# Attention and two MLPs on one core: order of the six passes that run before the MLP, its norms, its clips and its weight loads

## The diff under test

- In slots 0 to 5 TensorE transposes the first head's weights of pair n-1 before it does the memory product and the norms of pair n, and no longer waits for the norms of pair n-1 to be read.
- The norms take three matmuls instead of six: the sums of keys of both heads are two columns (zeros in the other head's rows), loaded once for all six pairs, and they land in bank 1.
- The matmuls on zeros start on a smaller memset (8 of 128 columns), go on with 6 of 448; 5 such matmuls after scores(1) are taken out.
- ScalarE clips the queries of pairs 4 and 5 (before: 4 alone). VectorE's weighting and adding of pair 3 in slot 5 goes to GpSimd.
- Weight loads of units 2 and 3 go from ScalarE's queue in slot 5 to the end of SyncE's slot 5; a few splits on ScalarE and VectorE's sum of the values change place.
- In slots 8 and 9 (`LEFT`) ScalarE copies both heads' memory products, where VectorE copied one. In slots 7 and 8 GpSimd does its low part of the features before the MLP unit's.

```diff
-Z_AT = 896
+NORM_BANK = 1
...
-LEAST_ON_SCALAR = 4
+LEFT = PAIRS + 2
+
+LEAST_ON_SCALAR = (4, 5)
...
+        norm_cols = At[:, NORM_BANK, NORM_COLS:NORM_COLS + 2 * len(NORM_TILES)]
...
@@ -380,12 +384,13 @@
                     sp.wait_ge(phi_done, n)
                     sp.wait_ge(q_lo, split_before(n))
                     sp.wait_ge(k_lo, split_before(n))
-                rows, end = (short, long)[a][pair(n)], Q_AT[a] + QL[a] + (n < OPENING)
+                rows, end = (short, long)[a][pair(n)], Q_AT[a] + QL[a]
                 if n == 0:
                     sp.dma_start(raw[:, MEM_AT[0]:end], rows[:, MEM_AT[0] - FROM[0]:]).then_inc(qkm_in[0], 16)
                     sp.dma_start(keys(raw, 0), rows[:, 0:KEYS_IN[0]]).then_inc(first_keys, 16)
-                else:
-                    sp.dma_start(raw_place(n)[:, FROM[a]:end], rows[:, 0:end - FROM[a]]).then_inc(qkm_in[odd(n)], 16)
+                    sp.dma_start(raw[:, 0:2 * OPENING], sums).then_inc(key_sums, 16)
+                else:
+                    sp.dma_start(raw_place(n)[:, FROM[a]:end], rows).then_inc(qkm_in[odd(n)], 16)
 
             def load_v(n):
...
@@ -396,7 +401,7 @@
 
                 w = QL[part(n)] // D
                 sp.wait_ge(mem_out, n + 1)
-                after(sp, mem_left, n - PAIRS + 1)
+                after(sp, mem_left, n - LEFT + 1)
                 after(sp, rn_sum, n)
                 sp.dma_start(rn[0:D, 6:6 + w], mem_place(n)[D:D + 1, 0, 0:w * D].rearrange("o (p i) -> o p i", p=D)).then_inc(n_cut, 16)
...
@@ -473,6 +478,10 @@
                 send_sums(front)
                 if last is not None:
                     store_tail(last)
+                if n == OPENING - 1:
+                    load_second(0, 2)
+                    load_first(0, 3)
+                    load_second(0, 3)
 
             def load_first(s, u):
...
@@ -583,7 +592,7 @@
                     last.then_inc(mem_done, 1)
                     for outer in (True, False):
                         if not outer:
-                            pe.wait_ge(mem_left, n - PAIRS + 1)
+                            after(pe, mem_left, n - LEFT + 1)
                             pe.wait_ge(mem_out, n + 1)
                         for q0, width, col, _, _ in TILES[1]:
...
@@ -608,21 +617,16 @@
 
             def norms(n):
 
-                pe.wait_ge(norm_zero, 1)
-                after(pe, x_sum, values_before(n - 1))
+                pe.wait_ge(key_sums, 16)
                 after(pe, norm_in, n)
                 for i, (q0, count) in enumerate(NORM_TILES):
-                    for h in range(2):
-                        r = slice(D * h, D * h + D)
-                        last = pe.matmul(At[0:count, 2 + h, NORM_COLS + i:NORM_COLS + i + 1], phi[r, q0:q0 + count],
-                                         raw_place(n)[r, Z_AT:Z_AT + 1], start=True, stop=True)
+                    col = NORM_COLS + 2 * i
+                    last = pe.matmul(At[0:count, NORM_BANK, col:col + 2], phi[:, q0:q0 + count], raw[:, 2 * n:2 * n + 2], start=True, stop=True)
                 last.then_inc(norm_done, 1)
 
             def transposes(b, h, n):
                 pe.wait_ge(p_exp, tiles_before(b) + NT[part(b)] * (h + 1))
                 if h == 0:
-                    if b < OPENING:
-                        pe.wait_ge(norm_in, b + 1)
                     after(pe, x_sum, values_before(b))
                     if n >= OTHER_BANKS:
...
@@ -665,26 +669,28 @@
                                              start=(j == 0 and pt is PTh), stop=(j == len(blocks) - 1))
                     last.then_inc(pv_done, 1)
 
-            def keep_warm(times, bank):
+            def keep_warm(times, bank, cols=S - P):
 
                 for _ in range(times):
-                    pe.matmul(At[:, bank, 0:S - P], mask[:, 0:P], mask[:, 0:S - P], start=True, stop=True)
+                    pe.matmul(At[:, bank, 0:cols], mask[:, 0:P], mask[:, 0:cols], start=True, stop=True)
 
             def slot(n, k):
                 front, back, _ = stage(n)
                 if k == 0 and front is not None:
                     scores(front)
-                    if front == 1:
-                        pe.wait_ge(mem_out, 1)
-                        keep_warm(5, 1)
                 if k == 2 and front is not None and front < OTHER_BANKS:
+
+                    if back is not None:
+                        transposes(back, 0, n)
                     after(pe, pt_lo, low_before(front - 1))
                     memory(front).then_inc(mem_done, 1)
+                    norms(front)
                     if front == 0:
                         keep_warm(3, 3)
-                    norms(front)
-                if k in (3, 4) and back is not None:
-                    transposes(back, k - 3, n)
+                if k == 3 and n >= OTHER_BANKS and back is not None:
+                    transposes(back, 0, n)
+                if k == 4 and back is not None:
+                    transposes(back, 1, n)
                 if k == 5 and back is not None:
                     plain_values(back) if back < PLAIN else values(back)
...
@@ -747,8 +753,10 @@
                     last.then_inc(y_done, 1)
 
             pe.wait_ge(mask_zero, 1)
+            keep_warm(8, 3, P)
+            pe.wait_ge(mask_zero, 2)
+            keep_warm(6, 3)
             pe.wait_ge(norm_zero, 1)
-            keep_warm(8, 3)
             pe.wait_ge(consts_ready, 2)
             for g in range(G_END):
...
@@ -764,10 +772,10 @@
 
         @block.scalar
         def _(sc):
-            def exps(n, h):
+            def exps(n, h, tiles=slice(None)):
                 if h == 0:
                     after(sc, rn_sum, n)
-                for i, (_, width, _, at, col) in enumerate(TILES[part(n)]):
+                for i, (_, width, _, at, col) in list(enumerate(TILES[part(n)]))[tiles]:
                     p = prob[:, n % 2, h, at:at + width]
                     sc.wait_ge(max_done, tiles_before(n) + NT[part(n)] * h + i + 1)
...
@@ -790,7 +798,7 @@
                 if n < OPENING:
                     sc.activation(mem_place(n)[:, 0, 0:ql], At[:, 0, 0:ql], ACT.Copy).then_inc(mem_out, 1)
                 else:
-                    h = slice(part(n), 2)
+                    h = slice(1 if n >= LEFT else 0, 2)
                     sc.activation(mem_place(n)[:, h, 0:ql], memory_bank(n)[:, h, :], ACT.Copy).then_inc(mem_out, 1)
 
...
@@ -830,7 +838,7 @@
             def phi_exponent(n):
                 ql = QL[part(n)]
                 sc.wait_ge(q_min, n + 1)
-                sc.activation(phi[:, 0:ql], phi[:, 0:ql], ACT.Exp, scale=-1.0 if n == LEAST_ON_SCALAR else 1.0).then_inc(phi_exp, 1)
+                sc.activation(phi[:, 0:ql], phi[:, 0:ql], ACT.Exp, scale=-1.0 if n in LEAST_ON_SCALAR else 1.0).then_inc(phi_exp, 1)
 
             def f_high(n):
...
@@ -880,24 +888,23 @@
                     sc.wait_ge(beta_in, 16)
                     sc.wait_ge(table_in, 1)
                     sc.activation(gates[:, 1, :], gates[:, 0, :], ACT.Exp, scale=-1.0).then_inc(gates_exp, 1)
-                memory_out(front)
                 if back is not None:
                     plain_weights(back)
+                memory_out(front)
                 if n == 1:
                     load_second(1)
                 if n >= 3:
                     split_slot(n - 3)
+                if front + 1 in LEAST_ON_SCALAR:
+                    least_q(front + 1)
                 if n == OPENING - 1:
-                    load_second(2)
-                    load_first(3)
-                if front + 1 == LEAST_ON_SCALAR:
-                    least_q(front + 1)
-                if n > 0:
-                    exps(front, 0)
-                if n < OPENING - 1:
+                    exps(front, 0, slice(0, 1))
+                    split_slot(last)
+                    exps(front, 0, slice(1, None))
+                else:
+                    if n > 0:
+                        exps(front, 0)
                     phi_exponent(front + 1)
-                else:
-                    split_slot(last)
                 exps(front, 1)
                 if n == 0:
                     load_first(1)
@@ -907,12 +914,10 @@
                     split_second(0)
                 if n == 2:
                     split_first(1)
-                if n == OPENING - 2:
-                    split_first(2)
                 if n == OPENING - 1:
                     phi_exponent(front + 1)
-                    load_second(3)
                     split_second(1)
+                    split_first(2)
 
             def load_first(u):
...
@@ -1079,7 +1084,7 @@
                 if n < OPENING:
                     ve.wait_ge(norm_done, n + 1)
                     ve.tensor_scalar(rnr[:, 6:RN].rearrange("p (h i) -> p h i", h=2)[:, :, 0:len(NORM_TILES)],
-                                     At[:, 2:4, NORM_COLS:NORM_COLS + len(NORM_TILES)], 1e-6, None, ALU.add).then_inc(norm_in, 1)
```

(59 more changed lines are left out.)

## The computation

```python
a = softmax(where(causal, -1e9, q @ k.T / 8)); local = a @ v
q_p = where(q > 0, q, exp(q) - 1) + 1
mem_out = (q_p @ M_prev) / (q_p @ z_prev + 1e-6)
g = sigmoid(beta)                                # per head
x = g * mem_out + (1 - g) * local                # -> (2304, 512)
h = x @ w_in                                     # (512, 2048)
x = where(h >= 1, h, where(h <= -1, 0, (h + 1)**2 / 4)) @ w_out
h = x @ w2_in
out = maximum(0.01 * h, h) @ w2_out
```

## Baseline

| | |
|---|---|
| median of 3 runs | 1002.87 us (1001.17 to 1003.42) |
| profiled execution | 1002.58 us, its span 1000.8 us |
| PE / PEld busy | 99% / 87% |
| DVE / ACT / POOL busy | 45% / 51% / 43% |
| TensorE clock granted | 1.00 |
| 0 to 12 us: PE, DVE, ACT, POOL busy; DMA | 10.55, 6.19, 6.17, 1.67 us; 217 GB/s |
| 12 to 20 us | 8.00, 6.83, 6.02, 4.10 us; 280 GB/s |
| 20 to 30 us | 10.00, 6.65, 8.74, 4.23 us; 168 GB/s |
| 30 to 40 us | 9.95, 8.60, 7.21, 7.68 us; 153 GB/s |
| 40 to 50 us | 9.67, 6.70, 7.87, 2.36 us; 306 GB/s |

### Profiler output for the unedited kernel

The page is one execution under the profiler, slowest core; times in us unless marked ns, Lnnn a source line. Parts: engine busy times, 40 slices in busy tenths (PEclk is TensorE's granted clock), DMA queues, the critical chain, the costliest instruction groups (busy, mean ns, idle before and its releaser), DMA issues.

```text
span 1000.8 us, 16729 instructions
## 1 busy us (share of the span) xinstructions
PE 992.4 (99%) x6236; PEld 872.1 (87%) x6236; DVE 446.2 (45%) x1117; ACT 512.6 (51%) x1120; POOL 425.4 (43%) x375
## 2 busy tenths in 40 slices
PE   9999999999999999999999999999999999999997
PEld 6889999989999999999999998888888888888897
DVE  6788756666657656666422274112111111211111
ACT  6787776867677676767534374222222222322121
POOL 3478656564554546455422286222222222222221
PEclk9999999999999999999999999999999999999999
DMA  7762322332313324132110453002000200200010
GB/s 223 221 185 78 92 61 64 81 79 70 91 50 83 81 59 103 50 83 61 39 45 22 119 197 105 22 1 60 5 22 0 64 22 1 64 1 1 1 43 22
DMA packets 98290, 66.77 MB, mean 67 GB/s; under 512 B 74272, under 2 KB 87840, under 8 KB 98208
## 3 DMA queue, kind: packets, MB, share of 16 engines
q1 hardware_dynamic: 96896, 61.23, 22.4%
q10 hardware_dynamic: 1312, 4.46, 1.3%
HBM read 54.53 MB, written 11.07 MB: 66 GB/s over the span
## 4 chain that ended last, share of the span: by engine, by line
PE 90%; ACT 2%; POOL 2%; issue 2%; DVE 2%; DMA 1%; ACTq 0%; DVEq 0%; POOLq 0%
PE Hp L715 13%; PE Hp L716 13%; PE Hp L717 13%; PE Yp L739 7%; PE Yp L740 7%; PE Yp L745 7%; PE At L739 6%; PE At L740 6%; PE At L745 6%; PE At L636 4%; PE At L664 4%; PE At L555 3%; PE At L606 1%; ACT prob L773 1%; POOL Gl L1387 1%
## 5 line engine op out<-in xcount | busy, mean ns | idle before, releaser
L1387 POOL TENSOR_TENSOR Gl<-Gl_raw,Gh 128x512 fp32r<-128x512 f32 x144 | 192.3, 1336 | 435.9 <-ACT Gh L980 435.7
L715 PE MATMUL Hp<-Xh,WAh 128*128 128x256 f32 (+1 forms) x704 | 214.6, 305 | 0.0
L716 PE MATMUL Hp<-Xl,WAh 128*128 128x256 f32 (+1 forms) x704 | 212.7, 302 | 0.0
L717 PE MATMUL Hp<-Xh,WAl 128*128 128x256 f32 (+1 forms) x704 | 212.6, 302 | 0.0
L1221 DVE TENSOR_TENSOR Gl_raw<-Hp,Gl_raw 128x512 f32<-128x512 f32 x72 | 49.8, 692 | 297.5 <-ACT Gl_raw L972 297.5
L972 ACT ACTIVATE Gl_raw<-Hp 128x512 f32<-128x512 f32 x72 | 43.1, 598 | 230.4 <-PE Hp L717 230.4
L715 PEld LDWEIGHTS Hp<-Xh,WAh 128*128 128x128 f32 x704 | 134.0, 190 | 8.3 <-issue 0.4
L716 PEld LDWEIGHTS Hp<-Xl,WAh 128*128 128x128 f32 x704 | 134.1, 191 | 7.7
L980 ACT ACTIVATE Gh<-Gl_raw 128x512 fp32r<-128x512 f32 x144 | 90.9, 631 | 94.1 <-DVE Gl_raw L1221 52.3
L717 PEld LDWEIGHTS Hp<-Xh,WAl 128*128 128x128 f32 x704 | 134.0, 190 | 5.0
L739 PE MATMUL Yp<-WBh,Gh 128*128 128x512 f32 x320 | 132.5, 414 | 0.0
(11 more groups left out here) (159 smaller groups left out, 1936.3 us busy)
## 6 DMA issues: line engine op xcount, KB each, us to landing
raw<-long SPq DMA_DIRECT2D x16, 480.0 KB, 4.0
WAl_raw<-w_in SPq DMA_DIRECT2D x12, 512.0 KB, 4.9
WBl_raw<-w_out SPq DMA_DIRECT2D x12, 512.0 KB, 3.8
Vs_raw<-v_long SPq DMA_DIRECT2D x16, 320.0 KB, 3.6
yT_scratch<-xraw SPq DMA_DIRECT2D x36, 128.0 KB, 2.5
prob<-yT_scratch SPq DMA_DIRECT2D x9, 512.0 KB, 4.2
out<-prob SPq DMA_DIRECT2D x34, 128.0 KB, 2.2
bc<-rn_scratch SPq DMA_DIRECT2D x32, 128.0 KB, 3.3
```

The source lines that it names most:

```text
L715: pe.matmul(h, WAh[:, f, j, :], xh, start=(j == 0), stop=False)
L716: pe.matmul(h, WAh[:, f, j, :], xl, start=False, stop=False)
L717: last = pe.matmul(h, WAl[:, f, j, :], xh, start=False, stop=(j == DT - 1))
L1387: gp.tensor_tensor(Gl[:, U % 2, :], act[:, U % 2, :], Gh[:, U % 2, :].bitcast(F32), ALU.subtract).then_inc(g_lo, 1)
```

## Expected

The prediction took a loop between engines to bound slots 0 to 5 and TensorE the rest. The opening's 2.0 us and the later slots' 0.3 us, less 0.2 us for weight loads, made 1000.8 us, range 998.6 to 1003.2 us.

## On the chip

About level: a run takes 0.30% less time than it did.

The kernel takes 999.27 us (median of 7 runs, 998.39 to 1000.50) where the kernel before, beside it, takes 1002.46 us (7 runs, 1001.17 to 1003.80): 3.2 us less, a ratio of 0.9970 with a 95% interval of 0.9959 to 0.9980. In the profiled executions the span falls from 1000.8 to 997.1 us.

What follows compares the result with a forecast made beforehand.

Steps and rivals of the forecast that it cites:

- TensorE limits everything behind the opening: After 42.86 us MLP matmuls keep TensorE the limit, so time lost in the opening comes off the whole kernel nearly undiminished.
- Little else can: Whole kernel: besides time the opening loses, little else can shorten it.
- 0.3 us from the later slots: Behind the opening: GpSimd's earlier feature split helps, ScalarE's larger copies give some back; 0.3 us gained.
- Slot 3 brings 0.4 us: Opening, slot 3: 0.4 us gained.
- slot 4 0.8 us: Slot 4: earlier exponentials and no wait for VectorE's clip, less ScalarE's own clip and copies; about 0.8 us gained.
- The earlier transposes and the clip on ScalarE: Slot 4: transposes first start exponentials some 0.7 us sooner; the clip on ScalarE removes its 0.71 us idle time.
- VectorE's two operations in slot 5, 0.5 us: Slot 5 loses two VectorE operations of 0.48 us each, one ahead of the last values; 0.5 us gained.
- Start, 0.2 us: Start of the kernel: 0.2 us gained.
- slots 1 and 2, 0.1 us: VectorE's clip stays there and slot 2's factors wait for a 5.55 us transfer; 0.1 us gained together.
- Late weight loads cost 0.2 us: End of slot 5 on SyncE: moved loads meet a stretch already at 306 GB/s; perhaps 0.2 us lost.
- in the worst case let TensorE starve (1005 us): After the opening: removed zeros, late loads and splits make TensorE wait beyond the gain; 1005 us; slower by over 0.2%: 0.11.

## Review

### Why the kernel became 3.2 us faster, and where the forecast missed

The forecast was 1000.8 us, 2.1 us less than before (range 998.6 to 1003.2 us, chance 0.50 for faster by over 0.2%), nearly all of it from the opening, slots 0 to 5. The kernel takes 999.27 us, 3.2 us less (ratio 0.9970, 0.9959 to 0.9980). The direction was right, and the time lies in the range. The gain has two parts, shown apart by runs. With the late edits (GpSimd's order and ScalarE's copies, slots 15 to 17) put back the ratio to the kernel before is 0.9987, with the late edits alone put into the kernel before it is 0.9985, so each part brings about 1.4 us in the timed runs. In the traces slots 16 and 17 bring 1.2 us and the opening, from the end of slot 2 on, 1.6 us.

The cause of the late 1.2 us is shown: two waits of TensorE, one behind the other, are gone. Of the opening's 1.6 us, 0.6 us is shown to be VectorE's two operations in slot 5; the cause of the remaining 1.0 us, slot 3's 1.2 us less 0.15 us that slot 4 loses, stays open.

- **TensorE limits everything behind the opening, so an earlier end of the opening is kept.** Right. The first memory product of slot 6 comes 1.92 us sooner, and 150 us later the kernel is still 1.94 us ahead.
- **"Little else can" give time; 0.3 us from the later slots.** This term was sized wrong: slots 16 and 17 give 1.2 us, four times as much. The trace of before had it: TensorE waited 1.3 us in two places, at 204.85 and 221.82 us, for GpSimd's low part of the features, as the only listed wait from 180 to 235 us. The late parts had been placed in slots 7 to 9, and between 45 and 180 us no wait of TensorE is listed. The forecast also had ScalarE's larger copies give some time back, but without them the gain is gone. The mechanism is two waits in a row. With GpSimd's old order alone put back TensorE waits 1.3 us for GpSimd; with VectorE's copy of the memory product alone put back it waits 1.2 us for VectorE; the time across slots 16 and 17 (41.94 us before) takes 42.20 and 41.93 us in these two, and only with both parts 40.74 us.
- **Slot 3 brings 0.4 us, slot 4 0.8 us.** The sum, 1.2 us, is near the 1.02 us of the traces, but by luck, as both shares are wrong: slot 3 goes from 6.85 to 5.68 us and slot 4 from 6.60 to 6.75 us. In slot 4 ScalarE took the clip on and its wait of 0.71 us went, but VectorE's feature sum now ran beside a GpSimd operation and lasted 1.03 us instead of 0.57 us, so the delay that the clip had borne only changed its place.
- **The earlier transposes and the clip on ScalarE as the causes in slots 3 and 4.** Not shown. With the old order of the transposes alone the time from slot 2 to slot 6 is 0.3 us longer than with the change, with the old clip alone 0.5 us, with both 2.0 us. But 0.6 us of slot 3 in each of the first two is one small VectorE addition (0.75 and 0.74 us in place of 0.16 us) that GpSimd held up, in the second where nothing was edited, and with both undone such operations make 1.8 of the 2.0 us. The timed ratios of the three (0.9982, 0.9980, 0.9984) can't be told apart. The kernel before loses time in slot 3 in the same way: its multiplication of the factors takes 0.49 us there in place of 0.17 us, and with the late edits alone an addition takes 0.78 us. So some 0.3 to 0.6 us of slot 3's 1.17 us are held-up operations that are gone. The shorter norms, which no run puts back, may have the rest.
- **VectorE's two operations in slot 5, 0.5 us.** Right: put back alone they cost 0.6 us (7.47 against 6.85 us for the last opening slot, 7.47 us before too).
- **Start, 0.2 us, slots 1 and 2, 0.1 us.** With the old start alone put back the first row maximum stays where it was (6.56 against 6.53 us), and the kernel at 999.6 us. The 0.67 us that the trace shows at the end of slot 0 are mostly chance, as the first row maximum scatters over 1.2 us from trace to trace with the same start, and slot 2 took 0.4 us back. The term isn't supported; it isn't refuted either, as 0.2 us lies below what these runs resolve.
- **Late weight loads cost 0.2 us, and in the worst case let TensorE starve (1005 us).** Neither shows: TensorE has no idle time listed from 40 to 50 us, and GpSimd's low parts of MLP units 0 to 18 keep their lead of 1.91 to 1.96 us. Putting the loads back made the kernel no faster (1000.67 us). What the loads' and the removed zeros' places are worth by themselves stays open, since in both runs a VectorE operation held up by 0.6 us falls into the same slot.

So the forecast's gain is 1.1 us short: 0.9 us are the late term and 0.2 us the price of the weight loads that doesn't show. The opening's total of 2.0 us came close (1.92 us in the traces), because slot 4's missing 0.95 us was made up by slot 3's extra 0.77 us.

### What to carry to other kernels

Look through the whole list of TensorE's waits, and work out in microseconds where each edited slot lies, before saying that a part of a change can't matter. Two waits that stand one behind the other must be taken away together: each removed alone brought nothing here, both 1.2 us.

When parts of a change are undone one at a time, compare the traces slot by slot and operation by operation, not by one stretch. Here one kernel was 0.5 us longer in a slot that its edit doesn't touch, by a single addition that lasted 0.74 instead of 0.16 us; read as the price of the edit, that would have been wrong.

### What the runs showed of the hardware

Tiny VectorE operations can be held up by GpSimd for the whole of its operation. The multiplication of 128x16 factors, two inputs, lasts 0.17 or 0.18 us in most slots. In the run with VectorE's copy in slots 16 and 17 put back, slot 4 (timeline):

```profile
37.04 0.86 POOL L1283 TENSOR_TENSOR PTl_raw<-mem,PTl_raw 128x320 f32<-128x320 f32 x1 [0.85 <-DMA PTl_raw<-rn_scratch]
...
37.07 0.85 DVE L1097 TENSOR_TENSOR rnr<-rnr,rn_gate 128x16 f32<-128x16 f32 x1
```

GpSimd starts 0.03 us sooner, and VectorE ends 0.02 us after it. In the kernel after the order is the other way, and nothing is lost:

```profile
36.95 0.17 DVE L1097 TENSOR_TENSOR rnr<-rnr,rn_gate 128x16 f32<-128x16 f32 x1
...
36.98 0.88 POOL L1283 TENSOR_TENSOR PTl_raw<-mem,PTl_raw 128x320 f32<-128x320 f32 x1 [0.91 <-DMA PTl_raw<-rn_scratch]
```

GpSimd's operation waits for a transfer in both. So 0.06 us in the arrival of a transfer, 0.03 us ahead of VectorE or 0.03 us behind it, decides over 0.6 to 0.7 us of the opening: 4 of the 14 traces have this multiplication at 0.67 to 0.85 us in slot 4, and 8 have it at 0.43 to 0.56 us in slot 2. An addition of only 128x6 factors takes 0.15 or 0.16 us free and up to 0.78 us beside GpSimd. The Trainium skill, "SBUF — State Buffer", section on SBUF's two separate sides, states it as a rule: a VectorE operation with two SBUF inputs and a GpSimd operation that reads SBUF take a shared port pair as "an **exclusive lock**, not a bandwidth split". The traces agree with that rule, down to 6 elements in each partition. The clip of slot 4 in the kernel before looks the same: 0.32 us in slots without GpSimd beside it, 0.98 us there, with GpSimd's 0.87 us operation begun 0.06 us sooner.

```profile
34.72 0.87 POOL L1298 TENSOR_TENSOR bc<-PTl_raw,bc 128x320 f32<-128x320 f32 x1
34.78 0.98 DVE L1107 TENSOR_SCALAR phi<-Rh_raw 128x320 f32<-128x320 f32 x1
```

The clip has one input only, so it isn't covered by two inputs; the Trainium skill's sentence names as its other condition a VectorE operation "in a 2-port perf mode", and no run here shows whether the clip runs in one. What looked like VectorE's work was mostly waiting.

TensorE's first matmuls vary from run to run: the 64x320 scores of slot 0 last 0.74 us in the trace before and 0.43 us in that of the kernel with the old start put back, while the granted clock of the first 12 us reads 1.00 (2.4 GHz) in both. The profile doesn't say why.
